# Clock-keeping products before the first scores, token rows placed from the rank by three engines, and expert matrices requested later

## What was changed

Three parts. First, 44 instead of 8 products of ones stand on TensorE between the turning of the powers and the first scores. Second, the position is not made by adding the first tile to the rank; the row inside the tile comes from the rank alone, and the tile from rank and first tile after that. The row one-hots (`row_oh`) are made without the token number, which now multiplies the tile's one-hot (`til_id`), so that one set of row one-hots serves for the token numbers and for the gates: 6 of 12 on VectorE, 3 on GpSimd and 3 on ScalarE (two activations each). The rank's comparison with the capacity moves from ScalarE to VectorE. Third, in the first expert stage, SyncE requests the second expert's matrices after the first gather has landed, and the third expert's second matrix after the second expert's first matrix (where the first expert has tiles of its own).

```diff
-    NT_POOL = NT // 4
-    NT_DVE = NT - NT_POOL
+    NT_POOL = NT_ACT = NT // 4
+    NT_DVE = NT - NT_POOL - NT_ACT
-    WARM_Y, WARM_LOGITS = 8, 14
+    WARM_Y, WARM_LOGITS, WARM_POWERS = 8, 14, 44
...
                             with sp.If(n < 2):
-
+                                sp.wait_ge(x_gathered[0][planned], 16)
                                 expert_w2(place, read_layer, read_e)
                             expert_w1(place, read_layer, read_e)
                         with sp.If(free > 0):
                             sp.wait_ge(w2_ready, NPC * (n - 1))
+                            if planned == 0:
+                                sp.wait_ge(w1_loaded[1 - place], 16 * ((n + 1) >> 1))
                             expert_w2(place, read_layer, read_e)
...
             def onehots(layer):
                 pool.wait_ge(rows_known, layer + 1)
-                for c in range(NT_DVE, NT):
-                    row_ids(gp, c).then_inc(row_id_pool, 1)
+                for c in range(NT_DVE, NT_DVE + NT_POOL):
+                    row_onehot(gp, c).then_inc(row_oh_pool, 1)
...
             def exponentials(layer):
-                if layer == 1:
-
-                    act.wait_ge(ranked, 2)
-                    sa.activation(rk2[:, :, :], rank_ps, ACT.Relu, scale=FAR, bias=cap_far[:, :]).then_inc(over_cap, 1)
                 act.wait_ge(ends_known, layer + 1)
                 copy(plan_ends[layer][0:1, :], ends[0:1, 1:E + 1]).then_inc(ends_sent, 1)
+                act.wait_ge(rows_known, layer + 1)
+                for n in range(NT_ACT):
+                    c = NT - NT_ACT + n
+                    sa.activation(row_off[n][:, :], iota_b[:, :], ACT.Abs, scale=-1.0, bias=row_f[:, c:c + 1])\
+                        .then_inc(row_off_ready, 1)
+                for n in range(NT_ACT):
+                    c = NT - NT_ACT + n
+                    act.wait_ge(row_off_ready, layer * NT_ACT + n + 1)
+                    sa.activation(row_oh[:, c, :], row_off[n][:, :], ACT.Relu, scale=-1.0, bias=ones_e[:, 0:1])\
+                        .then_inc(row_oh_act, 1)
...
                 ch.do(nv.reduce_sum(tiles[:, :], over[:, :, :], axis=AX.X))
+
+                dve.wait_ge(ranked, layer + 1)
+                ch.step(tt(rank_own[:, :, :], rank_ps, oh[:, :, :], ALU.mult))
                 nv.tensor_tensor_scan(ends[:, 1:E + 1], ones_e[:, :], tiles[:, :], 0.0, ALU.mult, ALU.add).then_inc(ends_known, 1)
+                ch.wait()
                 dve.wait_ge(ends_known, layer + 1)
-
-                dve.wait_ge(ranked, layer + 1)
+                with nc.allow_low_precision(reason="whole numbers, exact in float32"):
+                    ch.step(nv.reduce_sum(rank_i[:, :], rank_own[:, :, :], axis=AX.X))
+                ch.do(stt(first_own[:, :, :], over_c(ends[:, 0:E], NT), float(T), oh[:, :, :], ALU.mult, ALU.mult))
+                ch.step(ts(row_i[:, :], rank_i[:, :], T - 1, None, ALU.bitwise_and))
+                ch.step(nv.tensor_copy(rank_f[:, :], rank_i[:, :]))
+                ch.do(nv.reduce_sum(first_tok[:, :], first_own[:, :, :], axis=AX.X))
+                nv.tensor_copy(row_f[:, :], row_i[:, :]).then_inc(rows_known, 1)
+                start_tok = first_tok
                 if layer == 1:
-                    dve.wait_ge(over_cap, 1)
-                ch.do(stt(rk1[:, :, :], over_c(ends[:, 0:E], NT), float(T), rank_ps, ALU.mult, ALU.add))
-                rk = rk1
+
+                    ch.step(ts(far_tok[:, :], rank_f[:, :], cap[:, 0:1], FAR, ALU.is_ge, ALU.mult))
+                ch.do(tt(til_own[:, :], rank_i[:, :], row_i[:, :], ALU.subtract))
                 if layer == 1:
-                    ch.do(tt(rk3[:, :, :], rk1[:, :, :], rk2[:, :, :], ALU.add))
-                    rk = rk3
-                ch.do(tt(rk4[:, :, :], rk[:, :, :], oh[:, :, :], ALU.mult))
-                with nc.allow_low_precision(reason="whole numbers, exact in float32"):
-                    ch.do(nv.reduce_sum(pos_i[:, :], rk4[:, :, :], axis=AX.X))
-                ch.do(ts(row_i[:, :], pos_i[:, :], T - 1, None, ALU.bitwise_and))
-                nv.tensor_copy(row_f[:, :], row_i[:, :]).then_inc(rows_known, 1)
+                    ch.do(tt(first_far[:, :], first_tok[:, :], far_tok[:, :], ALU.add))
+                    start_tok = first_far
+                ch.do(tt(til_f[:, :], til_own[:, :], start_tok[:, :], ALU.add))
+                ch.do(tt(til_oh[:, :, :], over_c(iota_t[:, :], NT), over_e(til_f[:, :], NX), ALU.is_equal))
+                tt(til_id[:, :, :], til_oh[:, :, :], id_tab[:, :, :], ALU.mult).then_inc(place_ready, 1)
                 dve.wait_ge(rows_known, layer + 1)
-
-                ch.do(tt(til_f[:, :], pos_i[:, :], row_i[:, :], ALU.subtract))
-                tt(til_oh[:, :, :], over_c(iota_t[:, :], NT), over_e(til_f[:, :], NX), ALU.is_equal).then_inc(place_ready, 1)
                 for c in range(NT_DVE):
-                    row_ids(nv, c).then_inc(row_id_ready, 1)
+                    row_onehot(nv, c).then_inc(row_oh_ready, 1)
...
-                for c in range(NT):
-                    last = row_onehot(nv, c)
-                last.then_inc(row_oh_ready, 1)
...
             turn_powers()
-            keep_clock(p_x[:, 0, :], WARM_GROW)
+            keep_clock(p_x[:, 0, :], WARM_POWERS)
             score(0)
...
                 pe.wait_ge(place_ready, layer + 1)
-                turns = [*range(NT_DVE - 1), *range(NT_DVE, NT), NT_DVE - 1]
+                by_pool, by_act = range(NT_DVE, NT_DVE + NT_POOL), range(NT_DVE + NT_POOL, NT)
+                turns = [*by_pool[:1], *by_act[:1], *range(2), *by_pool[1:2], *by_act[1:2], *range(2, NT_DVE - 1),
+                         *by_pool[2:], *by_act[2:], NT_DVE - 1]
```

More of the change, by code:

```diff
@@ L117, in chain_program @@
         first_e = sb("first_e", [P, NT, E])
-        cap_far = sb("cap_far", [P, 1])
+        id_tab = sb("id_tab", [P, NT, NX], F16)
         probe = sb("probe", [P, E])
@@ L192, in chain_program @@
         used = sb("used", [P, E + 1])
[L193 to L197, removed]
+        rank_own = sb("rank_own", [P, NT, E])
+        first_own = sb("first_own", [P, NT, E])
+        first_tok = sb("first_tok", [P, NT])
+        rank_f = sb("rank_f", [P, NT])
+        rank_i = sb("rank_i", [P, NT], I32)
         row_i = sb("row_i", [P, NT], I32)
+        far_tok = sb("far_tok", [P, NT])
+        first_far = sb("first_far", [P, NT])
+        til_own = sb("til_own", [P, NT])
+        row_off = [sb(f"row_off{n}", [P, P]) for n in range(NT_ACT)]
         row_f = sb("row_f", [P, NT])
@@ L201, in chain_program @@
         row_oh = sb("row_oh", [P, NT, P], F16)
-        row_id = sb("row_id", [P, NT, P], F16)
+        til_id = sb("til_id", [P, NT, NX], F16)
         til_oh = sb("til_oh", [P, NT, NX], F16)
@@ L320, in chain_program @@
         row_oh_ready = sem("row_oh_ready")
-        row_id_pool = sem("row_id_pool")
-        row_id_ready = sem("row_id_ready")
-        over_cap = sem("over_cap")
+        row_oh_pool = sem("row_oh_pool")
+        row_off_ready = sem("row_off_ready")
+        row_oh_act = sem("row_oh_act")
         probed = sem("probed")
@@ L370, in row_onehot @@
             return eng.tensor_scalar(row_oh[:, c, :], iota_b[:, :], row_f[:, c:c + 1], None, ALU.is_equal)
-        def row_ids(eng, c):
-            return eng.tensor_scalar(row_id[:, c, :], iota_b[:, :], row_f[:, c:c + 1], ids[:, c:c + 1],
-                                     ALU.is_equal, ALU.mult)
         def by_place(eng, what, split):
@@ L498, in experts @@
                 sp.wait_ge(ends_sent, layer + 1)
-                end = [sp.value_load(plan_ends[layer][0:1, e:e + 1], min_val=0, max_val=NSLOT) for e in range(E)]
+                end_of = lambda e: sp.value_load(plan_ends[layer][0:1, e:e + 1], min_val=0, max_val=NSLOT)
+                end = end_of(0)
                 sp.reg_mov(older_end, 0)
-                sp.reg_mov(last_end, end[0])
+                sp.reg_mov(last_end, end)
                 for e in range(1, E):
-                    with sp.If(end[e] > end[e - 1]):
+                    older, end = end, end_of(e)
+                    with sp.If(end > older):
                         expert(layer, layer, e)
                         sp.reg_mov(older_end, sp.snap(last_end, min_val=0, max_val=NSLOT))
-                        sp.reg_mov(last_end, end[e])
+                        sp.reg_mov(last_end, end)
             for q in range(XRING):
@@ L920, in _ @@
             ch.do(nv.tensor_copy(mod_f[:, :], mod_i[:, :, 0]))
-            ts(cap_far[:, :], cap[:, :], -FAR, FAR, ALU.mult, ALU.add)
+            nv.tensor_copy(id_tab[:, :, :], over_e(ids[:, :], NX))
             tt(bias_t[:, :, :], over_e(mod_f[:, :], E), over_c(bias_in[:, 1, :], NT), ALU.mult)
@@ L1202, in place_ids @@
                 pe.wait_ge(place_ready, layer + 1)
-                turns = [*range(NT_DVE - 1), *range(NT_DVE, NT), NT_DVE - 1]
+                by_pool, by_act = range(NT_DVE, NT_DVE + NT_POOL), range(NT_DVE + NT_POOL, NT)
```

(15 more changed lines are left out.)

## The computation

```python
for t in range(S):
    cur = np.einsum('bhd,bhe->bhde', u[None] * kt, vt)
    y[:, :, t] = np.einsum('bhd,bhde->bhe', rt, state + cur)
    state = w[None, :, :, None] * state + np.einsum('bhd,bhe->bhde', kt, vt)
```

```python
e_idx = np.argmax(logits, axis=1)          # stage 2: logits = x @ w_gate + bias[modality]
h = np.maximum(x[mask] @ w1[e], 0.0)       # w1 384 x 1024, w2 1024 x 384
out[mask] = gate_w[mask, None] * (h @ w2[e])
```

## The kernel as it stood

| what | value |
|---|---|
| median of 3 runs | 380.01 us (379.39 to 382.12) |
| profiled execution, its own time | 380.48 us |
| span of the profiled execution | 378.8 us |
| busy: TensorE, VectorE, ScalarE, GpSimd | 358.3, 210.1, 136.7, 166.0 us |
| matmuls idle before the first scores (start 11.02 us) | 2.92 us, released by VectorE's rT |
| granted clock 4 to 8, 12 to 16, 24 to 64 us | 1.00, 0.50, 1.00 |
| first routing, row inside the tile known / last placing product begins / gather issued | 74.94 / 77.97 / 79.29 us |
| second routing, the same | 241.29 / 244.32 / 245.10 us |
| first request for matrices of the second expert, first routing | 80.26 us |
| turn of the first tile: first stage, second stage | 83.15, 248.76 us |

### Its profile

One profiled execution on the slowest core, in us unless ns is written; L12 is line 12 of the kernel. 1 busy time (PEld: TensorE's weight loads), 2 busy tenths in 40 slices (PEclk: granted clock), 3 DMA queues, 4 the chain that ended last, 5 costly groups with the idle time before them and its releaser, 6 DMA issues.

```text
span 378.8 us, 10390 instructions
## 1 busy us (share of the span) xinstructions
PE 358.3 (95%) x3278; PEld 348.8 (92%) x3279; DVE 210.1 (55%) x559; ACT 136.7 (36%) x285; POOL 166.0 (44%) x291
## 2 busy tenths in 40 slices
PE   7899999989999999999999998889999999999990
PEld 7788888879999999999999997779999999999990
DVE  4767777688987555555555584865114555155110
ACT  5166667504542222221112252015225545255210
POOL 6688886052655222233333361535334444245311
PEclk9599999989999999999999999899999999999996
DMA  7968996249997111111111501088279996591100
GB/s 266 412 203 285 388 366 214 73 123 362 385 398 291 42 42 42 42 42 42 42 42 42 209 19 34 9 269 319 65 238 346 342 336 222 213 349 41 31 21 17
DMA packets 31473, 68.41 MB, mean 181 GB/s; under 512 B 5525, under 2 KB 21188, under 8 KB 31312
## 3 DMA queue, kind: packets, MB, share of 16 engines
q1 hardware_dynamic: 27696, 57.76, 42.8%
q0 software_dynamic: 3744, 10.23, 8.5%
HBM read 59.15 MB, written 10.14 MB: 183 GB/s over the span
## 4 chain that ended last, share of the span: by engine, by line
PE 74%; POOL 11%; issue 5%; DVE 3%; ACT 1%; DMA 1%; POOLq 0%; ACTq 0%; DVEq 0%
PE p_h L1266 38%; PE p_o L1288 30%; PE p_xt L1243 3%; POOL sc L563 2%; POOL prod L556 2%; POOL prod L554 2%; POOL k_sc L571 2%; POOL row_id L373 2%; DVE bonus L852 1%; PE p_sc L1175 1%; DMA xg<-x_rows,src_idx 1%; PE p_y L1160 1%; PE p_x L1097 0%; POOL probe L658 0%; ACT y_row L799 0%
## 5 line engine op out<-in xcount | busy, mean ns | idle before, releaser
L1266 PE MATMUL p_h<-xT,w_sb 128*128 128x128 f32 x1296 | 149.3, 275 | 1.0 <-ACT xT L687 1.0
L1266 PEld LDWEIGHTS p_h<-xT,w_sb 128*128 128x128 f32 x1296 | 148.4, 192 | 1.3 <-issue 1.3
L1046 DVE CUSTOM_DVE_ANT_0 lg_prod<-y_row,wg_all 128x384 f32<-128x384 f32 x112 | 55.7, 553 | 41.2 <-ACT y_row L799 41.1
L1029 DVE SCALAR_TENSOR_TENSOR h_lo<-p_h,h_hi 128x512 fp32r<-128x512 f32 x54 | 37.3, 691 | 74.1 <-ACT h_hi L789 72.9
L1288 PE MATMUL p_o<-w_hi,h_hi 128*128 x216 | 74.9, 347 | 0.0
L1288 PE MATMUL p_o<-w_lo,h_hi 128*128 x216 | 72.7, 336 | 0.0
L1288 PE MATMUL p_o<-w_hi,h_lo 128*128 x216 | 72.7, 336 | 0.0
L789 ACT ACTIVATE h_hi<-p_h 128x512 fp32r<-128x512 f32 x54 | 32.3, 599 | 111.3 <-PE p_h L1266 111.3
L597 POOL TENSOR_TENSOR dst_mark<-zeros 128x1 f32<-128x1 f32 x54 | 14.1, 261 | 103.4 <-DVE y_row L1046 66.5
L875 DVE TENSOR_TENSOR w_lo<-w_raw,w_hi 128x1024 fp32r<-128x1024 f32 x36 | 41.9, 1221 | 7.5 <-ACT w_hi L687 7.5
L597 POOL TENSOR_TENSOR src_mark<-zeros 128x1 f32<-128x1 f32 x54 | 18.9, 351 | 50.4 <-PE p_xt L1243 33.6
(11 more groups left out here) (183 smaller groups left out, 387.4 us busy)
## 6 DMA issues: line engine op xcount, KB each, us to landing
w_raw<-in_moe_w SPq DMA_DIRECT2D x12, 1536.0 KB, 9.5
w_sb<-in_moe_w SPq DMA_DIRECT2D x12, 1536.0 KB, 9.4
nat<-in_rkv SPq DMA_DIRECT2D x11, 576.0 KB, 7.9
krT<-in_kr_by_dim SPq DMA_DIRECT2D x12, 512.0 KB, 7.3
x_rows<-x_rows SPq DMA_DIRECT2D x12, 192.0 KB, 2.5
out<-zeros SPq DMA_DIRECT2D x1, 2304.0 KB, 16.9
wg_all<-in_moe_w_gate_by_expert SPq DMA_DIRECT2D x1, 1536.0 KB, 7.0
xg<-x_rows,src_now POOLq DMA_INDIRECT x27, 5.8
```

What stands on the lines that cost most here:

```text
L1029: stt(h_lo[:, at, :], p_h[n][:, :, :], 0.0, h_hi[:, at, :].bitcast(F32), ALU.max, ALU.subtract).then_inc(h_ready[layer], 1)
L1046: last = nv.tensor_tensor_reduce(out=lg_prod[:, n, :], in0=y_row[par][:, 0:DM], in1=wg2_all[:, e, :], op0=ALU.mult, op1=ALU.add, scale=1.0 ...
L1266: last = mm(p_h[half][:, f, :], w1_sb[place][:, c, col:col + P], xT[:, c, :], start=(c == 0), stop=(c == DC - 1))
```

## On the chip

The edit cost 0.78% of the run time.

The changed kernel took 382.75 us (median of 5 runs, 381.43 to 383.49) against 380.01 us before. The ratio is 1.0078, 95% interval 1.0051 to 1.0105: it became slower by 0.8%, where a gain of 0.8% was forecast. The profiled execution took 381.43 us, with a span of 379.7 us against 378.8.

A forecast was written before the change was run, and what follows sets the result against it. It took GpSimd to pace attention to about 62 us, with no slack later. Attention 1.6, routings 0.5 and 0.6 and gather 0.5 summed to 3.2 us off, so 376.8 us, range 374.9 to 379.0.

The forecast's parts named there:

- The step that failed: Expert matrices, requested after the first gather: they come some 2 to 3 us later, before the second tile needs them.
- The gain of attention: Start of attention: 44 products keep the clock at 1.00, GpSimd's pace begins 1.6 us earlier, and all reaches the end.
- The reason given: Attention: GpSimd takes over at 24.34 us, paces everything to about 62 us and has no slack later.
- The routings: Both routings: faster row one-hots on GpSimd take 0.5 us off the first and 0.6 us off the second.
- GpSimd's three matrices: Routings: they end last at 2.86 us and take about 2.1 us if GpSimd gains in VectorE's ratio.
- The gather: First gather: 3.82 us with matrix requests under way; without them 0.5 us comes off.
- The way to the other side: GpSimd's comparison costs as before and late matrices make TensorE wait about 4 us in tiles two and three: about 382 us.
- The other condition: Routings, needed for the about 382 us outcome: GpSimd's comparison costs as much as before.

## Review

### Why the prediction was wrong

I forecast 376.8 us and a gain of 3.2; it took 382.75 us, 2.7 more than before.

**The step that failed** is the sentence that the expert matrices "come some 2 to 3 us later, before the second tile needs them". It looked at the first of the two new waits (the second expert's matrices after the first gather) and at the second expert alone. The other, the wait of the third and later experts for the first matrix of the expert before, it left at nothing, without a reason. That wait is the main cause of the slowdown: with it alone taken out of the changed kernel the time was 377.92 us, 4.8 us less, and with it put on the matrix that lands first instead of the one that lands last it was 378.02 us. The two waits added to the kernel before, with nothing else, made 382.26 us out of 379.85.

**How it costs.** The change lets the third expert's request leave only when the second expert's first matrix has landed. That matrix is the last in the queue, so each request finds the DMA engines empty: they moved about 400 GB/s up to 90 us, 76 and 25 GB/s in the two stretches of 2 us from 90 to 94, and again 38 from 104 to 106. Busy time by stretch of the changed kernel around the first gap (the last two numbers are the DMA engines' share and GB/s):

```profile
90.00:90.50 0.50, 0.50 (x5) 0.50 (x4) 0.50 (x1) 0.50 (x2) 0.50 (x1) 1.00 0.55 197
90.50:91.00 0.50, 0.50 (x5) 0.50 (x4) 0.50 (x2) 0.50 (x1) 0.50 (x2) 1.00 0.12 49
91.00:91.50 0.50, 0.50 (x4) 0.29 (x2) 0.50 (x1) 0.06 (x1) 0.50 (x1) 1.00 0.12 49
...
91.80:92.20 0.40, 0.00 (x0) 0.00 (x0) 0.40 (x1) 0.40 (x1) 0.35 (x1) 1.00 0.00 0
92.50:93.20 0.70, 0.70 (x8) 0.70 (x8) 0.70 (x2) 0.00 (x0) 0.55 (x2) 1.00 0.00 0
93.20:93.50 0.30, 0.30 (x5) 0.30 (x5) 0.30 (x3) 0.00 (x0) 0.30 (x1) 1.00 2.17 113
```

The bulk ended by about 90.3 us. From 90.5 to nearly 91.8 us a tail was left at a share of 0.12, about two of 16 engines. The landing was signalled at 92.19, the next request left at 92.21, and bytes came again from 93.2 us on. So the gap of 2.9 us is about 1.5 us of tail, 0.4 us from the last packet to the signal, and 1.0 us from the request to the first bytes. The Trainium skill, "DMA: Bandwidth & Descriptors", section "Anatomy of one DMA — SWDGE (gpsimd) path", gives a DMA that GpSimd requests a fixed cost of about 2 us, most of it the wait for the confirmation of the last write. This matrix was requested by SyncE, and here 0.4 us passed between its last packet and the signal.

What the kernel before had in reserve stands in these two lines of its trace: the request of the third expert's first matrix (start us, us), and the time to landing of the three such matrices requested between 80 and 101 us.

```profile
90.05 0.37 SPq L436 DMA_DIRECT2D w_sb<-in_moe_w  x1
DMA to landing us min/median/max: 12.2/13.6/13.7
```

Before the change the third expert's matrix was requested at 90.05 us; the three such matrices landed 12.2 to 13.7 us after their requests, so this one by 103.8 at the latest, and TensorE wanted it at 104.85: a slack of at least 1.1 us, and not much more. The change started TensorE 3.4 us earlier and let the matrix land at 104.49: TensorE waited 0.6 us for the second expert's matrix and 2.3 us for the third's, and 0.2 us after it had begun again, at 104.85 us, its granted clock fell from 1.00 to 0.50, so that 48 products took 7.25 us instead of 5.36. Those rows stood in the trace of before (request, landing, start of the tile), and the forecast did not put them side by side.

**The gain of attention, forecast 1.6 us:** right in its first steps. With 44 products of ones ahead of the first scores the clock stayed at 1.00, TensorE's idle before them fell from 2.92 to 0.32 us, and a group of scores took 1.16 us where it had taken 2.08. GpSimd's fourth diagonal, from which the forecast counted, began at 22.07 us instead of 24.34, and the routing 2.30 us earlier. The size is less sure than that pair of traces: the products alone, on the kernel before, gave 1.5 us in their trace and a time ratio of 0.9987 (0.996 to 1.0014). The reason given, that GpSimd paces attention, is not shown. From 28 to 60 us TensorE sat idle at no time in either kernel (16.00 us busy in 28 to 44 and in 44 to 60), while GpSimd waited 0.67 us in each unit, and in the changed kernel the chain of waits ran through TensorE from 27.4 us on. A unit took 4.7 us on both engines, so these runs do not tell which one sets the pace.

**The routings, forecast 0.5 and 0.6 us:** 0.57 us in the first (6.72 against 7.29 us from the first reduction to the source indices, the token numbers for the gather), and 0.69 in the second (6.90, from 238.72 to 245.62 us, against 7.59, from 237.04 to 244.63). The forecast took GpSimd's three matrices at 2.1 us; they took 1.79 in the first routing, and VectorE's six end last (75.06 against 74.60 us).

**The gather, forecast 0.5 us:** 3.32 us against 3.82, as forecast. The wait for it also covers up that SyncE now reads the experts' ends one at a time, which, by the code, lets the request leave earlier. With both waits removed the request left 1.1 us ahead of the gather, the gather took 7.58 us, and the kernel 384.24 us. The forecast named neither the early request nor what the wait prevents.

**The way to the other side** that the forecast named, late matrices that make TensorE wait about 4 us in the second and third tile and 382 us, is half of what happened: the waits were 2.9 us and the slow clock 1.9. That the time came out near the 382 us named there is in part luck, for that sum had no slow clock in it and a second condition that didn't come. The other condition, a GpSimd comparison as slow as before, didn't hold. The outcome got a chance of 0.04 for slower by over 1%, and the range ended at 379.0 us; that was too narrow for a path that I had not followed.

**What stays open.** With the later of the two waits gone the gain was 1.7 us by the ratio (0.6 to 2.8), while the profiled executions differ by 3.1 (377.42 against 380.48). Each of them lies half a microsecond off the median of its kernel, to opposite sides (377.92 and 379.98), so this pair flatters the gain by about 1 us; how much of that is attention's, whose end moved by 1.2 us between six traces with the same 44 products, isn't settled. The later wait costs only together with the first one: with the first taken out, the kernel took 384.41 us with the later one and 384.24 without it. Why the first of these waits delays the second tile by 0.6 us wasn't tried either.

### What to carry to other kernels

A wait that orders two transfers should hang on one that isn't the last in its queue: ordering on the last one left the DMA engines nearly empty for 2 to 3 us each time here, and ordering on the one before it gave the same order for nothing. When a change starts the consumer earlier and the loads later, write down for every load, not only for the first, when it is requested, how long it takes to land and when it is wanted; a slack of one or two microseconds does not carry a shift of 3.4. And where a sequence of register reads stands ahead of a request, shortening it can move the request: see what it now stands in front of.

### What the runs showed of the hardware

A small gather shares the DMA engines with whatever was requested ahead of it: 3.3 to 3.5 us with nothing ahead (four traces), 3.8 with a request of 3 MB one microsecond behind it, 7.6 to 7.9 with the same request one microsecond ahead. The Trainium skill, "DMA: Bandwidth & Descriptors", section "Queues, rings and completion order", says that each DMA engine takes turns between its queues a packet at a time; the traces agree in part: with both waits removed the gather landed at 84.04 us, before the 3 MB were through (88.7 us), but after their first half (83.3 us).

One instruction of GpSimd that compares 128 x 128 elements with a number took 0.60 us, and 0.95 us with a multiplication by a second number in it; VectorE's took 0.17 to 0.20 and 0.23 us.

A matrix of 1.5 MB that SyncE requested was signalled 0.4 us after its last packet, and its last packets came at 49 GB/s for more than 1 us after the bulk.

TensorE's granted clock fell to 0.50 behind the wait of 2.3 us (no matmul from 102.35 to 104.62 us), and stayed at 1.00 through waits of 0.6 and 1.6 us: the products after those took 5.62 us. So a short wait for a load can cost nearly its own length again. The length of the wait doesn't decide it alone. In the kernel before, the clock fell at 78.6 us while products of ones ran, after waits of 0.80, 0.17 and 0.26 us. In the first routing of the changed kernel TensorE waited 1.09 us and the clock stayed at 1.00; without the two waits of SyncE it waited as long at the same place and the clock fell at 75.7 us.
